# Strassen's algorithm for the first matrix of the second expert layer, and gates applied as rows leave PSUM

**Profiler page.** The page is one execution under the profiler, slowest core; times in us unless marked ns, Lnnn a source line. Parts: engine busy times, 40 slices in busy tenths (PEclk is TensorE's granted clock), DMA queues, the critical chain, the costliest instruction groups (busy, mean ns, idle before and its releaser), DMA issues.

```text
span 1459.4 us, 18534 instructions
## 1 busy us (share of the span) xinstructions
PE 1419.9 (97%) x7023; PEld 1183.5 (81%) x7024; DVE 515.5 (35%) x935; ACT 355.8 (24%) x627; POOL 229.6 (16%) x252
## 2 busy tenths in 40 slices
PE   8999989999589999999999999999999999999999
PEld 7999678888458888888888888888888888888887
DVE  7887662232453222222222222222222222222222
ACT  4887432322221111121111111121111112121100
POOL 2111022222221111120211111120211111120200
PEclk9999999999799999999999999999999999999999
DMA  5442371121400000000101000000101000010001
GB/s 105 101 96 59 124 260 57 43 101 43 151 29 30 29 29 30 29 29 29 57 0 57 29 29 29 29 29 29 57 0 57 29 29 29 29 34 25 0 20 67
DMA packets 70461, 74.40 MB, mean 51 GB/s; under 512 B 42640, under 2 KB 42640, under 8 KB 70416
## 3 DMA queue, kind: packets, MB, share of 16 engines
q1 hardware_dynamic: 64800, 65.35, 14.2%
q0 software_dynamic: 2576, 8.39, 1.7%
q10 hardware_dynamic: 3040, 0.06, 0.1%
HBM read 63.30 MB, written 10.49 MB: 51 GB/s over the span
## 4 chain that ended last, share of the span: by engine, by line
PE 92%; DVE 4%; issue 2%; DMA 1%; POOL 1%; ACT 0%; SPq 0%; POOLq 0%; DVEq 0%
PE ps L1761 36%; PE ps L1731 35%; PE ps L1629 6%; PE ps L1651 5%; PE ps L1446 2%; PE ps L1375 1%; PE ps L1405 1%; PE ps L1638 1%; PE ps L1563 1%; PE ps L1388 1%; PE ps L1440 1%; PE ps L1360 1%; POOL wsplit L670 1%; DMA v_all<-in_v_dram 1%; PE ps L1609 0%
## 5 line engine op out<-in xcount | busy, mean ns | idle before, releaser
L1731 PE MATMUL ps<-x_hi,wsplit 128*128 128x512 f32 x1536 | 484.1, 390 | 1.4 <-DVE x_lo L1266 1.4
L1761 PE MATMUL ps<-wsplit,h_hi 128*128 128x512 f32 x1536 | 474.6, 390 | 0.0
L1731 PEld LDWEIGHTS ps<-x_hi,wsplit 128*128 128x128 f32 x1536 | 289.1, 188 | 61.6 <-DVE x_lo L1266 1.8
L1761 PEld LDWEIGHTS ps<-wsplit,h_hi 128*128 128x128 f32 x1536 | 289.1, 188 | 59.8
L847 ACT ACTIVATE h_hi<-ps 128x512 fp32r<-128x512 f32 x192 | 114.8, 598 | 866.8 <-PE ps L1731 866.8
L1761 PE MATMUL ps<-wsplit,h_lo 128*128 128x512 f32 x768 | 299.5, 390 | 0.0
L1731 PE MATMUL ps<-x_lo,wsplit 128*128 128x512 f32 x768 | 299.3, 390 | 0.0
L670 POOL TENSOR_TENSOR wsplit<-stage,wsplit 128x2048 fp32r<-128x2048 f32 x32 | 147.1, 4598 | 820.6 <-ACT wsplit L843 820.6
L1289 DVE SCALAR_TENSOR_TENSOR h_lo<-ps,h_hi 128x512 fp32r<-128x512 f32 x192 | 132.7, 691 | 404.9 <-ACT h_hi L847 404.7
L1331 DVE SCALAR_TENSOR_TENSOR acc<-ps,mix,acc 128x512 f32<-128x512 f32 x192 | 143.9, 750 | 347.9 <-PE ps L1761 347.9
L1761 PEld LDWEIGHTS ps<-wsplit,h_lo 128*128 128x128 f32 x768 | 144.6, 188 | 30.1
(11 more groups left out here) (239 smaller groups left out, 979.6 us busy)
## 6 DMA issues: line engine op xcount, KB each, us to landing
stage<-in_moe_w_dram SPq DMA_DIRECT2D x40, 1024.0 KB, 5.2
first_raw<-in_moe_w_dram SPq DMA_DIRECT2D x4, 1024.0 KB, 7.9
q_raw<-in_q_dram SPq DMA_DIRECT2D x12, 256.0 KB, 3.3
k_raw<-in_k_dram SPq DMA_DIRECT2D x12, 256.0 KB, 4.2
v_all<-in_v_dram SPq DMA_DIRECT2D x12, 256.0 KB, 4.6
x_rows_dram<-x_rows SPq DMA_DIRECT2D x12, 256.0 KB, 3.6
y_rows<-y_rows_dram SPq DMA_DIRECT2D x12, 256.0 KB, 4.8
out_dram<-acc SPq DMA_DIRECT2D x12, 256.0 KB, 2.0
```

The lines of the kernel that those rows point to most:

```text
L1731: last = pe.matmul(ps[:, f, :], w_part[:, ws], x_part[:, kc, toks], start=(kc == 0 and n == 0), stop=(kc == KD - 1 and n == 2))
L1761: last = pe.matmul(ps[:, 4 + t, :], h_part[:, s % 2, kc, ts], w_part[:, ks], start=(kc == 0 and n == 0), stop=(kc == 3 and n == 2))
```

**Old kernel.**

| | before |
|---|---|
| median of three runs | 1458.73 us (1458.69 to 1463.12) |
| the profiled execution | 1461.2 us, span 1459.4 us |
| PE busy (matmul) | 1419.9 us, 97% of the span |
| PEld busy (weight loads) | 1183.5 us, 81% |
| DVE / ACT / POOL busy | 515.5 / 355.8 / 229.6 us |
| PE busy in 360 to 420 us and in 420 to 480 us | 43.36 of 60 us, 55.25 of 60 us |
| granted clock in these two stretches | 0.86, 0.94 |
| PE busy in 600 to 1400 us, granted clock | 800 of 800 us, 1.00 |

**Computes.**

```python
N, D, E, F = (1536, 512, 8, 1024)
# first expert layer (x: attention output)
    out[mask] = gate_w[mask, None] * (np.maximum(x[mask] @ w1[e], 0.0) @ w2[e])
# second expert layer (x: output of the first)
    logits = x @ w_gate
    P = np.exp(logits - logits.max())
    for _ in range(8):
        P /= P.sum(1, keepdims=True) + 1e-09
        P /= P.sum(0, keepdims=True) + 1e-09
        P *= N / E
    for e in range(E):
        h = np.maximum(x @ w1[e], 0.0)
        out += P[:, e:e + 1] * (h @ w2[e])
```

**Change tried.** The product of the rows with the second layer's first matrix is made by Strassen's algorithm in Winograd's form, one level deep. The rows are cut in halves of 768 and the 512 input values in halves of 256; the weights are cut in the same way over the input and in pairs of 128-wide pieces of the hidden width. One `up` covers 2 x 384 rows by 2 x 128 hidden values with seven products of two 128-deep parts, so 7 x 2 x 3 = 42 matmuls of 384 columns. VectorE forms the sums of row blocks ahead of the transposes (seven operands for four), GpSimd forms the sums of weight blocks for each expert, and four sums of products are formed by ScalarE and VectorE between PSUM and SBUF; two further sums are accumulated in PSUM. `down` is made for 6 tiles of 128 rows at a time, 12 matmuls of 512 columns each; there are eight `up` and four `down` for each expert, in the order up, up, down, with no `up` ahead. The hidden values have one buffer. The gates of the first layer are placed by twelve matmuls and multiplied into each expert block as it leaves PSUM, in the copy that was there before, and the scaling of the loaded rows is gone. The first two units' results go to `acc` by copies that are scaled later, which replaces its memset. The rounds of column sums are laid behind tiles of `down`.

```diff
+        gate_hi = take("gate_hi", [PART, TILES], f32r)
+        gate_lo = take("gate_lo", [PART, TILES])
+        slot_gate = take("slot_gate", [PART, 24])
...
-        x2_hi = at("x2_hi", [PART, KD, N], f32r, R0 + 64 * KB)
...
-        lg2T = at("lg2T", [PART, 3, 512], f32, R0 + 184 * KB)
+        TH = N // 2
+        CT = TH // 2
+        OPS = 7
+        OP_B11, OP_B21, OP_B22, OP_T1, OP_T2, OP_T3, OP_T4 = range(OPS)
+        OP_A11, OP_A12, OP_S3, OP_A22, OP_S1, OP_S2, OP_S4 = range(OPS)
+        x2_lo = at("x2_lo", [PART, OPS, 2, TH], f32r, R0)
+        x2_hi = at("x2_hi", [PART, OPS, 2, TH], f32r, R0 + 42 * KB)
+        acc = at("acc", [PART, TILES, DM], f32, R0 + 84 * KB)
+        y_rows = at("y_rows", [PART, TILES, DM], f32, R0 + 84 * KB)
+        h2_hi = at("h2_hi", [PART, 2, 2, 2, CT], f32r, R0 + 108 * KB)
+        h2_lo = at("h2_lo", [PART, 2, 2, 2, CT], f32r, R0 + 120 * KB)
+        comb_a = at("comb_a", [PART, 3, 3, 256], f32, R0 + 108 * KB)
+        comb_b = at("comb_b", [PART, 3, 256], f32, R0 + 132 * KB)
+        w1_raw = at("w1_raw", [PART, 2, OPS, 256], f32, R0 + 136 * KB)
+        w1_lo = at("w1_lo", [PART, 2, OPS, 256], f32r, R0 + 136 * KB)
+        w1_hi = at("w1_hi", [PART, 2, OPS, 256], f32r, R0 + 150 * KB)
+        w2_raw = at("w2_raw", [PART, 4, DM], f32, R0 + 164 * KB)
+        w2_hi = at("w2_hi", [PART, 4, DM], f32r, R0 + 172 * KB)
+        w2_lo = at("w2_lo", [PART, 4, DM], f32r, R0 + 180 * KB)
+        t_u2 = at("t_u2", [PART, 2, CT], f32, R0 + 188 * KB)
+        t_u3 = at("t_u3", [PART, CT], f32, R0 + 191 * KB)
+        t_c21 = at("t_c21", [PART, CT], f32, R0 + 192 * KB + 512)
...
+        def x2_bank(i):
+            return 4 if i == 1 else 0
+        def x2_banks(i):
+            return banks(x2_bank(i), 4)[:, 0:OPS * 256].rearrange("p (o n) -> p o n", n=PART)
+        def x2_part(x, i):
+            return x[:, :, :, i * PART:(i + 1) * PART].rearrange("p o k n -> p (o k) n")
+        def tile_of(u, t):
+            return (t // 3) * (TILES // 2) + (u % 2) * 3 + t % 3
...
+            def load_w1(e, p):
+                for a in range(2):
+                    o = (2 * p + a) * PART
+                    sp.dma_start(w1_raw[:, p % 2, 2 * a:2 * a + 2, :].rearrange("p o (k f) -> p (o k) f", k=2),
+                                 w1b_v[bass.ds(e, 1), :, :, o:o + PART].rearrange("e p k f -> p (e k) f")) \
+                      .then_inc(w1_loaded[p % 2], 16)
+            def load_w2(e, hu):
+                sp.dma_start(w2_raw[:, :, :],
+                             w2b_v[bass.ds(e, 1), :, 4 * hu:4 * hu + 4, :].rearrange("e p k n -> p (e k) n")) \
+                  .then_inc(w2_loaded, 16)
+            def load_next_half(e, hu, e_next, hu_next):
+                sp.wait_ge(w2_split, e * 2 + (hu + 1))
+                load_w2(e_next, hu_next)
+                for j in range(2):
+                    sp.wait_ge(up_done, e * 56 + 7 * (4 * hu + 2 + j + 1))
+                    load_w1(e_next, 2 * hu_next + j)
...
+            def split_w1(e, p):
+                j, k = p % 2, e * 4 + p
+                pool.wait_ge(w1_loaded[j], e * 64 + 32 * (p // 2 + 1))
+                pool.tensor_tensor(w1_raw[:, j, OP_S1, :], w1_raw[:, j, OP_S3, :], w1_raw[:, j, OP_A22, :], ALU.add) \
+                    .then_inc(w1_summed, 1)
+                pool.tensor_tensor(w1_raw[:, j, OP_S3, :], w1_raw[:, j, OP_A11, :], w1_raw[:, j, OP_S3, :], ALU.subtract) \
+                    .then_inc(w1_summed, 1)
+                pool.wait_ge(w1_summed, e * 16 + (4 * p + 1))
+                pool.tensor_tensor(w1_raw[:, j, OP_S2, :], w1_raw[:, j, OP_S1, :], w1_raw[:, j, OP_A11, :], ALU.subtract) \
+                    .then_inc(w1_summed, 1)
+                pool.wait_ge(w1_summed, e * 16 + (4 * p + 3))
+                pool.tensor_tensor(w1_raw[:, j, OP_S4, :], w1_raw[:, j, OP_A12, :], w1_raw[:, j, OP_S2, :], ALU.subtract) \
+                    .then_inc(w1_summed, 1)
+                pool.wait_ge(w1_rounded, e * 8 + (2 * p + 2))
+                for o in range(OPS):
+                    last = pool.tensor_tensor(w1_lo[:, j, o, :], w1_raw[:, j, o, :], w1_hi[:, j, o, :], ALU.subtract)
+                last.then_inc(w1_split, 1)
+            def split_w2(e, hu):
+                for c in range(4):
+                    pool.wait_ge(w2_rounded, e * 8 + (4 * hu + c + 1))
+                    last = pool.tensor_tensor(w2_lo[:, c, :], w2_raw[:, c, :], w2_hi[:, c, :], ALU.subtract)
+                last.then_inc(w2_split, 1)
+            def split_half(e, hu):
+                split_w1(e, 2 * hu)
+                split_w1(e, 2 * hu + 1)
+                split_w2(e, hu)
...
...
+            def w1_round(e, p):
+                j = p % 2
+                act.wait_ge(w1_summed, e * 16 + (4 * p + 4))
+                w_raw = w1_raw[:, j, :, :].rearrange("p o n -> p (o n)")
+                w_out = w1_hi[:, j, :, :].rearrange("p o n -> p (o n)")
+                for n in range(2):
+                    act.activation(w_out[:, n * 896:(n + 1) * 896], w_raw[:, n * 896:(n + 1) * 896], ACT.Copy) \
+                       .then_inc(w1_rounded, 1)
+            def w2_round(e, hu, c, begin=False):
+                if c == 0:
+                    act.wait_ge(w2_loaded, e * 32 + 16 * (hu + 1))
+                    if not begin:
+                        act.wait_ge(down_done, e * 24 + 12 * hu)
+                act.activation(w2_hi[:, c, :], w2_raw[:, c, :], ACT.Copy).then_inc(w2_rounded, 1)
+            def x2_round(i):
+                act.wait_ge(x2_transposed, i + 1)
+                act.activation(x2_part(x2_hi, i), x2_banks(i), ACT.Copy).then_inc(x2_rounded, 1)
+            def up_evacuate(e, u, j, hook=None):
+                g, begin = 2 * u + j, isinstance(e, int) and e == 0
+                act.wait_ge(up_done, e * 56 + (7 * g + 1))
+                if not (begin and g < 2):
+                    act.wait_ge(h2_split, e * 32 + (4 * g - 4))
+                act.activation(t_u2[:, g % 2, :], ps[:, 0, 0:CT], ACT.Copy).then_inc(p1_copied, 1)
+                w2_now = u % 2 == 0 and j == 0
+                if w2_now:
+                    w2_round(e, u // 2, 0, begin=(begin and u == 0))
+                act.wait_ge(up_done, e * 56 + (7 * g + 4))
+                if not (begin and u == 0):
+                    act.wait_ge(down_done, e * 24 + 6 * u)
+                act.activation(h2_hi[:, j, 0, 0, :], ps[:, 0, 0:CT], ACT.Relu).then_inc(c11_rounded, 1)
+                if w2_now:
+                    w2_round(e, u // 2, 1)
+                if hook is not None:
+                    hook()
+                act.wait_ge(c22_made, e * 8 + (g + 1))
+                act.activation(h2_hi[:, j, 1, 1, :], t_u3[:, :], ACT.Relu).then_inc(c22_rounded, 1)
+                if w2_now:
+                    w2_round(e, u // 2, 2)
+                act.wait_ge(c21_made, e * 8 + (g + 1))
+                act.activation(h2_hi[:, j, 1, 0, :], t_c21[:, :], ACT.Relu).then_inc(c21_rounded, 1)
+                if w2_now:
+                    w2_round(e, u // 2, 3)
+                act.wait_ge(c12_made, e * 8 + (g + 1))
+                act.activation(h2_hi[:, j, 0, 1, :], t_u2[:, g % 2, :], ACT.Relu).then_inc(c12_rounded, 1)
...
+            def out_copy(u, t):
+                act.wait_ge(down_done, 6 * u + t + 1)
+                act.activation(acc[:, tile_of(u, t), :], ps[:, 4 + t % 3, :], ACT.Copy).then_inc(out_bank_free, 1)
...
+            def act_expert(e):
+                w1_round(e, 0)
+                w1_round(e, 1)
+                for u in range(4):
+                    up_evacuate(e, u, 0)
+                    up_evacuate(e, u, 1)
+                    if u == 1:
+                        w1_round(e, 2)
+                        w1_round(e, 3)
+            with act.Fori(0, E - 1) as r:
+                act_expert(r + 1)
...
+            dve.tensor_tensor(gate_hot[:, :, 1, :], block_eq[:, :, :], gate_lo[:, :].unsqueeze(2).to_broadcast(t24),
+                              ALU.mult).then_inc(gates_hot, 1)
+            dve.tensor_copy(wg2_x[:, 0:4, :], wg2[:, :, :])
+            dve.tensor_tensor(wg2_x[:, 4:6, :], wg2[:, 0:2, :], wg2[:, 2:4, :], ALU.add)
...
+            link(dve.tensor_copy(slot_gate[:, :], ps[:, 5, 0:24]))
+            link(dve.tensor_tensor(slot_gate[:, :], ps[:, 5, 24:48], slot_gate[:, :], ALU.add))
             with dve.Fori(0, PAIRS) as i:
...
+                                          ALU.mult).then_inc(y_copied, 1)
+            def x2_combine(i):
+                y1, y2 = y_rows[:, i, :], y_rows[:, i + TILES // 2, :]
+                comb = comb_a[:, i, :, :] if i < 3 else comb_b[:, :, :]
+                dve.wait_ge(y_loaded[i], 16)
+                dve.wait_ge(y_loaded[i + TILES // 2], 16)
+                if i > 3:
+                    dve.wait_ge(x2_transposed, i)
+                dve.tensor_tensor(comb[:, 1, :], y2[:, 256:512], y2[:, 0:256], ALU.subtract)
```

(219 more changed lines are left out.)

331 lines of the change are left out of this document (132 added, 199 removed).

**Predicted.** TensorE was taken to set the time from 385 us on. From 1458.7 us: up -56, down's wait +6, head +8, transposes +4, gates +3, column-sum stalls -5, giving 1419 us, range 1405 to 1440 us.

**Effect.** New time over old: 0.9677, so faster.

The changed kernel takes 1414.09 us (median of four runs, 1412.44 to 1414.86) against 1460.92 us (median of four, 1458.69 to 1463.12) for the kernel before: ratio 0.9677, 95% interval 0.9664 to 0.9689, some 47 us less. Its profiled span is 1412.9 us, 46.5 us less than that of before.

A forecast was written before the change was run, and what follows sets the result against it.

The forecast's parts named there:

- The price of a matmul of 384 columns: In up: a line through the measured 256- and 512-column steps gives 173 ns; weight loads do not bound it.
- The wait of `down` for the last hidden rest: At down's start: rest needed 1.4 us after up ends, arrives after 1.5; 0.2 us in each of 32 units, 6 us.
- The predicted 0.1 us of slack at the last product: In up: the third product's sum meets the last product about 0.1 us early.
- VectorE's chain as the way to a slower kernel: In up: nine VectorE operations slowed by GpSimd make fifth to seventh products wait 1 us, 64 times; 1483 us; slower 0.03.
- The gates: Placing the gates of the first layer costs 3 us.
- The head: Start of the second layer: seven operands for four, third pair waits for the first's banks; 8 us more until up starts.
- The 4 us for 36 more transposes: Transposes of the row operands: 36 more of them cost 4 us.
- The stalls of the column sums: Stalls at the column sums in the kernel before, about 5 us, are hidden after the change.
- the term of matmuls: In up: 2304 matmuls of 512 columns, 522 us, become 2688 of 384, 466 us; 56 us less.

The follow-up runs named there:

- the gates part alone: Kernel before, with gates placed by twelve matmuls and multiplied into each expert block, without scaling of the loaded rows; 1456.55 us, ratio 0.9976 to the kernel before.

**Why the prediction was right, and where its terms were off.**

**The main cause.** TensorE's stream sets the time of the second expert layer, and the change makes it shorter: 2304 matmuls of 512 columns at 226.7 ns became 2688 of 384 columns at 173.6 ns, 522 us to 467 us, 56 us less. The prediction had 173 ns and 56 us. Two `up` took 14.58 us in every stretch of the steady part. Making one of the seven products twice cost 173.5 ns for each added matmul in the steady part and 63 us in all, and left the kernel 17 us slower than before. So it is the seventh-for-eight saving that pays for the change; the smaller matmuls, of 384 for 512 columns, have by themselves a higher price per column (0.452 against 0.443 ns).

**The price of a matmul of 384 columns** was the step that carried the forecast. It was read off two sizes of the same trace, 256 and 512 columns, and came out within 1 ns. The weight loads, 189 ns by their mean duration, looked as if they would bind at 173.6 ns. They did not: the recorded duration of a load is longer than the step from one to the next, and loads of 128 columns had started 114 ns apart in the attention. The Trainium skill, in "TensorE: Matmul & The Clock Gate", section "LDWEIGHTS (loading the stationary operand)", gives the columns divided by 1.2 in ns, an estimated 107 ns for 128. The trace agrees: in the kernel before, 12 transposes with their loads took 1.47 us from 392.15 us on, the last of them some 0.29, so they started 107 ns apart. Its section "Back-to-back issue gap" gives N/2.4 plus 2.5 ns for a single matmul by itself, an estimated 162.5 ns for 384 columns, and about 131 ns for each matmul of 512 columns in a sustained stream. Here each matmul costs some 13 ns over N/2.4 at both sizes, 226.7 ns at 512, and the measurement decides.

**The wait of `down` for the last hidden rest** was set at 6 us and is about 2 us: 16.38 us against 72 x 226.7 ns = 16.32 us, in 32 units. Two steps were off. By the forecast's own figures, needed after 1.4 us and there after 1.5, the wait is 0.1 us and not 0.2, 3 us in all. And VectorE's chain is shorter than forecast. The rest that `down` needs arrived 1.2 us after `up` ended (1301.37 against 1300.15 us), not 1.5, and only the weight load of the seventh matmul was put off, by 0.16 us, almost all of it covered by the matmul before:

```profile
1300.82 0.55 DVE L1466 SCALAR_TENSOR_TENSOR h_lo<-t_c,h_hi 128x384 fp32r<-128x384 f32 x1
...
1301.42 0.19 PEld L2007 LDWEIGHTS ps<-w_hi,h_hi 128*128 128x128 f32 x1 [0.16 <-DVE h_lo L1466]
```

The predicted 0.1 us of slack at the last product was enough: no wait for that sum shows in the steady part.

**VectorE's chain as the way to a slower kernel**: the forecast named this as the strongest rival: slowed by GpSimd, nine operations in each `up` would hold the later products back, to 1483 us. It named a real thing with the wrong effect. Beside GpSimd's work VectorE's operations with both inputs in SBUF do take longer, in the timeline of the changed kernel:

```profile
1292.71 3.06 POOL L741 TENSOR_TENSOR w_lo<-w_raw,w_hi 128x512 fp32r<-128x512 f32 x2 [0.38 <-ACT w_hi L928]
1293.05 0.62 ACT L928 ACTIVATE w_hi<-w_raw 128x512 fp32r<-128x512 f32 x1
1293.07 0.56 DVE L1495 TENSOR_TENSOR t_u<-ps,t_u 128x384 f32<-128x384 f32 x1
1293.54 1.08 DVE L1466 SCALAR_TENSOR_TENSOR h_lo<-t_c,h_hi 128x384 fp32r<-128x384 f32 x1
...
1294.55 1.64 DVE L1466 SCALAR_TENSOR_TENSOR h_lo<-t_u,h_hi 128x384 fp32r<-128x384 f32 x1
1296.11 0.54 DVE L1471 TENSOR_TENSOR t_u<-ps,t_u 128x384 f32<-128x384 f32 x1
```

1.08 and 1.64 us stand for the 0.55 us of the same operation alone. But it falls behind the last sum of an `up`, where VectorE otherwise rests, and the next `up` did not wait. With 28.6 us more VectorE work put at that place in 600 to 1400 us the pace did not change at all.

**The gates** were forecast to cost 3 us and in fact gave 3.8 us (1.9 to 5.0) when made alone. The placing showed no cost in the chain: the last matmul of the first layer started at 369.02 us in the changed kernel, at 368.59 with the gates part alone and at 368.90 before. The forecast overlooked that the scaling of the loaded rows stood on the path at the head of the layer, four operations in 7.32 us beside two GpSimd operations of 4.6 us (three of them took 1.27 us at 395.38 us, with GpSimd idle), and that its removal is part of the change.

**The head** was forecast at 8 us more, and `up` began 8.4 us later. The figure is right by luck, since two errors cancel: the gates part begins `up` 5.4 us earlier, and the rest of the change 13.8 us later. Of those, 3.8 us are VectorE's combining beside GpSimd's low parts and what followed from it, a part of which may be the clock: with these held back the way from the issue of the loads to `up` was 17.97 us instead of 21.76. The rest is seven operands for four, in longer steps (1.67 and 2.02 us for rounding and rest of 1792 elements), and the third pair that waits for the first pair's banks; it was not taken apart further.

**The 4 us for 36 more transposes** counted work twice: 26 of them come before the first `up`, in the 8 us of the head. The other ten are in expert 0. **The stalls of the column sums**, 5 us to be hidden, show less: what expert 0 costs above a later expert fell from 23.9 to 22.4 us, ten transposes included.

**The sum.** The forecast took off 40 us and came to 1419 us; the spans differ by 46.5 us, and 1414.09 us were measured. The matmuls gave the 56 us. Against them stand 2 us in `down`, where 6 were forecast, and 8.4 us at the head, the gates' part included, where 8 and 3 were forecast; expert 0 gave 1.5 us, where the added transposes and the hidden stalls made 1. So the term of matmuls carried the forecast, and the 6.5 us that it had too little are for the most part the wait of `down` (4 us) and the head with the gates (2.6 us).

**What to carry to other kernels.**

Where TensorE streams without a gap, price a change of matmul count and width from two widths of the same trace, with the fixed part of each matmul, and take the start-to-start step and not the recorded duration of matmuls or weight loads. Fewer products pay in full there, and work added to VectorE where it otherwise rests cost nothing in the pace here (28.6 us of it). At the head of a stage the same work is all on the path: list what stands between the last store and the first matmul, before and after, also what the change takes away.

**What the runs showed of the hardware.**

- A VectorE operation with both inputs in SBUF slows beside GpSimd and one with an input in PSUM does not. Combining 128x256 took 0.42 us alone and 0.83 to 0.95 us beside GpSimd's subtractions; the rest of the hidden values 0.55 us alone and up to 1.64 us; L1495, which reads PSUM, kept 0.56 us beside them. The Trainium skill, in "SBUF — State Buffer", section "SBUF: two separate sides", describes a port pair of VectorE and GpSimd that an operation of either holds to its end, also a VectorE one with two SBUF inputs. The traces agree: the operation of 1.64 us ended at 1296.19 us, 0.42 us after GpSimd's two at 1295.77. The scaling in the kernel before, which has one tensor input in SBUF, was held up as well: 7.32 us for four.
- A wait of 3.2 us on TensorE, between transposes at the head, went with half clock (0.50) for the 14 transposes after it (3.22 us), and a wait of 1.4 us in the same place with full clock (1.00, 1.72 us). With one product made twice, and the same head, the clock was at 0.50 already ahead of a wait of 2.2 us. So at half clock these transposes cost 1.5 us more; that the longer stall brought the clock down is not shown.
